# Tile 4 of a fused attention and two MLPs: the deviation between two GpSimd products, a scan ahead of solu, another loop order in the first h, and a normalise in two halves

## The diff under test

It does five things. On GpSimd, in step 4, the inverse deviation of tile 2 moves from behind the last operation of the step to between the product of k and the product of r, and the product of k waits for g alone. On VectorE, in `first_steps`, `find_max(2)` goes ahead of `decay_to_end(2, 2)`; `lnt_lo_part(4, 0, 1)` and `decay_to_end(4, 0)` go ahead of `make_solu(4, 0)`; and `normalise(4, 0)` goes ahead of `sum_factors(4, 0)`. `normalise` is two instructions of 512 columns in all steps, and TensorE's first four transposes wait for the first of them, the other four for the second. In `mlp1_block` TensorE waits for the second half of `lnt_lo` in the middle of the block, and not ahead of it. In the first h (tile 0) the loop over the thirds of the contraction goes outside of the loop over the two halves of the columns.

```diff
@@ -447,6 +447,11 @@
                                         factors[:, :].unsqueeze(2).to_broadcast([P, HEADS, D]),
                                         ALU.mult).then_inc(bonus_ready, 1)
 
+            def invert_deviation(m):
+                at_least(pool, var_ready, m - 1)
+                nc.gpsimd.tensor_tensor(rstd[:, :], var_eps[:, :], minus_half[:, :],
+                                        ALU.pow).then_inc(rstd_ready, 1)
+
             def step(m, b, c):
                 p = b % 2
                 second = isinstance(m, int) and m == 1
@@ -455,7 +460,8 @@
                 if live(m, 0):
                     at_least(pool, rk_loaded[p], loads_of(b, m, 16))
                     early = isinstance(m, int) and m < B
-                    if early:
+                    apart = isinstance(m, int) and m <= B
+                    if apart:
                         pool.wait_ge(g_ready, m + 1)
                     else:
                         at_least(pool, q_ready, m + 1)
@@ -466,7 +472,9 @@
                         nc.gpsimd.tensor_tensor(k, k, g_sb[0:ROWS, :, 2:C + 2], ALU.mult).then_inc(k_ready, 1)
                         if second:
                             make_bonus(m, p)
-                        if early:
+                        if isinstance(m, int) and m == B:
+                            invert_deviation(m)
+                        if apart:
                             pool.wait_ge(q_ready, m + 1)
                         nc.gpsimd.tensor_tensor(r, r, q_sb[0:ROWS, :, 0:C], ALU.mult).then_inc(kr_ready, 1)
                     at_least(pool, vrk_loaded[p], loads_of(b, m, 16))
@@ -485,10 +493,8 @@
                         gv_lo_part(m)
                 if isinstance(m, int) and m == 3:
                     w_mid_lo_part(0)
-                if live(m, 2):
-                    at_least(pool, var_ready, m - 1)
-                    nc.gpsimd.tensor_tensor(rstd[:, :], var_eps[:, :], minus_half[:, :],
-                                            ALU.pow).then_inc(rstd_ready, 1)
+                if live(m, 2) and not (isinstance(m, int) and m == B):
+                    invert_deviation(m)
                 if isinstance(m, int) and TILES - B <= m < TILES:
                     gv_first_hi(m - (TILES - B))
                     gv_first_lo(m - (TILES - B))
@@ -684,8 +690,10 @@
 
             def normalise(m, b):
                 at_least(dve, rstd_ready, m - 1)
-                nc.vector.tensor_scalar(solus[b % 2], solus[b % 2], neg_mean[:, :], rstd[:, :],
-                                        ALU.add, ALU.mult).then_inc(ln_ready, 1)
+                for half in range(2):
+                    part = solus[b % 2][:, half * HALF:(half + 1) * HALF]
+                    nc.vector.tensor_scalar(part, part, neg_mean[:, :], rstd[:, :],
+                                            ALU.add, ALU.mult).then_inc(ln_ready, 1)
 
             def w_in_lo_part(k):
                 dve.wait_ge(w_in_hi_made, k + 1)
@@ -781,8 +789,8 @@
                 w_in_lo_part(2)
                 mask_scores(2)
                 sum_factors(1, 1)
+                find_max(2)
                 decay_to_end(2, 2)
-                find_max(2)
                 decay_from_start(2, 2)
                 keep_y(2)
                 invert_sum(2)
@@ -813,15 +821,15 @@
                 w_mid_lo_part(2)
                 w_mid_lo_part(3)
                 invert_sum(4)
+                lnt_lo_part(4, 0, 1)
+                decay_to_end(4, 0)
                 make_solu(4, 0)
-                lnt_lo_part(4, 0, 1)
                 update_state(4, 0)
                 x_lo_part(4)
-                decay_to_end(4, 0)
                 decay_from_start(4, 0)
                 decay_state(4, 0)
+                normalise(4, 0)
                 sum_factors(4, 0)
-                normalise(4, 0)
 
             def step(m, b, c):
                 p = b % 2
@@ -931,21 +939,21 @@
                     last = nc.tensor.transpose(lnt_ps[:, j * P:(j + 1) * P], solus[b % 2][:, k * P:(k + 1) * P], ident[:, :])
                 last.then_inc(lnt_done, 1)
 
-            def mlp1_block(b, j, i):
+            def mlp1_block(b, j, i, second_half=0):
                 pair = (b // 2 - 2 + b % 2) % 2
                 at_least(pe, yt_kept, i - (0, 2, 1)[j])
                 bank = mlp1_banks[j]
                 for k in range(KF1):
+                    if k == KF1 // 2:
+                        at_least(pe, lnt_lo_ready, second_half)
                     cols = slice(j * P, (j + 1) * P)
                     last = three_pass(bank[:, 0:2 * P], w_mid_hi[:, k, cols], w_mid_lo[:, k, cols],
                                       lnt_hi[pair][:, k, :, :], lnt_lo[pair][:, k, :, :], k == 0, k == KF1 - 1)
                 last.then_inc(mlp1_done, 1)
 
             def mlp1_part(n, b, c):
-                if b % 2 == 1:
-                    at_least(pe, lnt_lo_ready, 2 * n - 2)
                 for j, i, *_ in mlp1_blocks(b, c):
-                    mlp1_block(b, j, i)
+                    mlp1_block(b, j, i, 2 * n - 2 if b % 2 else 0)
 
             def w_in_product(n):
                 at_least(pe, x_lo_ready, n)
@@ -953,17 +961,24 @@
                     at_least(pe, solu_ready, n - 1)
                 else:
                     at_least(pe, squares_done, n - 1)
-                for f in range(2):
+                def part(f, j):
                     cols = slice(f * HALF, (f + 1) * HALF)
+                    return three_pass(h_ps[:, cols], x_hi[:, j, :], x_lo[:, j, :],
+                                      w_in_hi[:, j, cols], w_in_lo[:, j, cols], j == 0, j == KD - 1)
+
+                if isinstance(n, int) and n == 1:
                     for j in range(KD):
-                        if isinstance(n, int) and n == 1:
-                            pe.wait_ge(w_in_lo_made, j + 1)
-                        last = three_pass(h_ps[:, cols], x_hi[:, j, :], x_lo[:, j, :],
-                                          w_in_hi[:, j, cols], w_in_lo[:, j, cols], j == 0, j == KD - 1)
+                        pe.wait_ge(w_in_lo_made, j + 1)
+                        for f in range(2):
+                            last = part(f, j)
+                else:
+                    for f in range(2):
+                        for j in range(KD):
+                            last = part(f, j)
                 last.then_inc(h_done, 1)
 
             def transpose_ln_first(n, b, c):
-                at_least(pe, ln_ready, n - 1)
+                at_least(pe, ln_ready, 2 * n - 3)
                 at_least(pe, lnt_lo_ready, 2 * n - 4)
                 if b % 2 == 0:
                     for _, i, *_ in mlp1_blocks((b - 1) % B, c if b else c - 1)[1:]:
@@ -972,6 +987,7 @@
 
             def transpose_ln_second(n, b):
                 at_least(pe, lnt_lo_ready, 2 * n - 3)
+                at_least(pe, ln_ready, 2 * n - 2)
                 transpose_ln(b, 1)
 
             def scores(n, b):
@@ -1051,23 +1067,19 @@
                         transpose_ln_second(n, b)
                     if ramp:
                         keep_warm(KEEP_WARM // 2)
-                blocks = mlp1_blocks(b, c)
-                if b % 2 == 1 and blocks and state_ends(n):
-                    at_least(pe, lnt_lo_ready, 2 * n - 2)
+                blocks = [(j, i, 2 * n - 2 if b % 2 else 0) for j, i, *_ in mlp1_blocks(b, c)]
                 if state_ends(n):
-                    mlp1_block(b, *blocks[0][0:2])
+                    mlp1_block(b, *blocks[0])
                     blocks = blocks[1:]
                 if live(n, 0):
                     transpose_y(n)
                     if ramp and n < B - 1:
                         keep_warm(KEEP_WARM // (1 if n == 0 else 2))
-                if b % 2 == 1 and blocks and not state_ends(n):
-                    at_least(pe, lnt_lo_ready, 2 * n - 2)
                 if isinstance(n, int) and n == 3:
                     for q in range(2):
                         pe.wait_ge(w_mid_lo_made[q], KF1 // 2)
-                for j, i, *_ in blocks:
-                    mlp1_block(b, j, i)
+                for block in blocks:
+                    mlp1_block(b, *block)
 
             def gate_or_value(which, n, p, f):
                 if which == 0:
```

## What the kernel has to compute

```python
for t in range(S):                                   # attention, B=4, H=8, S=768, D=48
    cur = einsum('bhd,bhe->bhde', u[None] * kt, vt)
    y[:, :, t] = einsum('bhd,bhde->bhe', rt, state + cur)
    state = wt[:, :, :, None] * state + einsum('bhd,bhe->bhde', kt, vt)
x = y.transpose(0, 2, 1, 3).reshape(3072, 384)
h = x @ w_in                                         # first MLP, 384 -> 1024 -> 384
e = exp(h - max(h)); sm = e / (sum(e) + 1e-9)
solu = h * sm
ln = (solu - mean(solu)) / sqrt(var(solu) + 1e-6) * g_ln
x = ln @ w_out
gate = sigmoid(x @ w_gate)                           # second MLP, 384 -> 1536 -> 384
out = (gate * (x @ w_val)) @ w_out2
```

## Where the time went without the edit

| | |
|---|---|
| device time, median of three runs | 830.13 us |
| the profiled execution's own time | 828.56 us |
| span of that execution | 826.8 us |
| TensorE (PE) busy | 810.4 us, 98% of the span |
| VectorE (DVE) busy | 404.0 us, 49% |
| ScalarE (ACT) busy | 247.6 us, 30% |
| GpSimd (POOL) busy | 187.7 us, 23% |
| TensorE's share of the chain that ended last | 92% |
| mean granted TensorE clock | 0.996 of full speed |

### Its profile

How to read it: one execution, slowest core, us unless ns; L and a number is a source line. 1 busy time by engine, 2 the same in 40 slices (tenths; PEclk the granted TensorE clock), 3 DMA queues, 4 the chain that set the end, 5 groups by cost and what they waited for, 6 DMA issues and landing times.

```text
span 826.8 us, 12717 instructions
## 1 busy us (share of the span) xinstructions
PE 810.4 (98%) x4976; PEld 728.0 (88%) x4976; DVE 404.0 (49%) x627; ACT 247.6 (30%) x465; POOL 187.7 (23%) x208
## 2 busy tenths in 40 slices
PE   7989999999999999999999999999999999999998
PEld 6878998999999998889888888888888888888887
DVE  7978778778778777642233222223222322322222
ACT  2452343433334333352232222212122222212212
POOL 7653554545436357420000000000000000000000
PEclk9999999999999999999999999999999999999999
DMA  9532252342433425141010101101010101001001
GB/s 283 172 114 79 85 155 88 101 146 78 139 107 110 161 92 161 49 134 43 16 38 1 40 3 36 38 1 39 0 38 0 38 0 38 0 0 39 1 1 39
DMA packets 27169, 55.81 MB, mean 67 GB/s; under 512 B 2560, under 2 KB 16000, under 8 KB 27136
## 3 DMA queue, kind: packets, MB, share of 16 engines
q1 hardware_dynamic: 27136, 55.35, 21.0%
HBM read 45.90 MB, written 9.44 MB: 67 GB/s over the span
## 4 chain that ended last, share of the span: by engine, by line
PE 92%; DVE 3%; issue 2%; POOL 2%; ACT 1%; DMA 0%; POOLq 0%; ACTq 0%; DVEq 0%
PE out_ps L926 6%; PE out_ps L924 6%; PE gate_ps L925 6%; PE gate_ps L926 6%; PE out_ps L925 6%; PE gate_ps L924 6%; PE val_ps L926 6%; PE val_ps L924 6%; PE val_ps L925 6%; PE y_ps L1009 4%; PE h_ps L924 4%; PE h_ps L926 4%; PE h_ps L925 4%; PE lnt_ps L931 3%; PE mlp_ps L924 2%; PE mlp_ps L926 2%
## 5 line engine op out<-in xcount | busy, mean ns | idle before, releaser
L882 DVE TENSOR_TENSOR prod<-gate,val_ps 128x512 f32<-128x512 f32 x71 | 48.8, 688 | 258.4 <-ACT gate L618 258.4
L618 ACT ACTIVATE gate<-gate_ps 128x512 f32<-128x512 f32 x71 | 42.5, 599 | 277.8 <-PE val_ps L926 277.8
L926 PE MATMUL out_ps<-wo_hi,prod_lo 128*128 128x384 f32 x288 | 97.1, 337 | 0.0
L924 PE MATMUL out_ps<-wo_hi,prod_hi 128*128 128x384 f32 x288 | 97.0, 337 | 0.0
L925 PE MATMUL out_ps<-wo_lo,prod_hi 128*128 128x384 f32 x288 | 96.7, 336 | 0.0
L926 PE MATMUL gate_ps<-y_hi,gv_lo 128*128 128x512 f32 (+1 forms) x219 | 86.0, 393 | 0.0
L925 PE MATMUL gate_ps<-y_lo,gv_hi 128*128 128x512 f32 (+1 forms) x219 | 85.8, 392 | 0.0
L924 PE MATMUL val_ps<-y_hi,gv_hi 128*128 128x512 f32 (+1 forms) x219 | 84.7, 387 | 0.0
L926 PE MATMUL val_ps<-y_hi,gv_lo 128*128 128x512 f32 (+1 forms) x219 | 84.6, 386 | 0.0
L924 PE MATMUL gate_ps<-y_hi,gv_hi 128*128 128x512 f32 (+1 forms) x219 | 84.6, 386 | 0.0
L925 PE MATMUL val_ps<-y_lo,gv_hi 128*128 128x512 f32 (+1 forms) x219 | 84.6, 386 | 0.0
(11 more groups left out here) (109 smaller groups left out, 1679.4 us busy)
## 6 DMA issues: line engine op xcount, KB each, us to landing
vrk_sb<-in_vrk SPq DMA_DIRECT2D x24, 576.0 KB, 6.0
rk_sb<-in_rk SPq DMA_DIRECT2D x24, 448.0 KB, 4.2
wq_sb<-in_w SPq DMA_DIRECT2D x24, 227.5 KB, 2.8
y_scratch<-yt_sb SPq DMA_DIRECT2D x36, 128.0 KB, 3.5
y_raw<-y_scratch SPq DMA_DIRECT2D x6, 768.0 KB, 4.3
gv_raw<-in_w_gate_val SPq DMA_DIRECT2D x20, 192.0 KB, 5.9
out<-out_sb SPq DMA_DIRECT2D x5, 768.0 KB, 3.5
wo_raw<-in_w_out SPq DMA_DIRECT2D x1, 2304.0 KB, 8.7
```

Of the source, the lines that this page charges most:

```text
L618: nc.scalar.activation(gate[:, i, :], gate_ps[i][:, :], ACT.Sigmoid).then_inc(gate_ready, 1)
L882: nc.vector.tensor_tensor(prod[:, i, :], gate[:, i, :], val_ps[i][:, :], ALU.mult).then_inc(prod_ready, 1)
L924: nc.tensor.matmul(out_ap, hi, w_hi, start=first, stop=False)
L926: return nc.tensor.matmul(out_ap, lo, w_hi, start=False, stop=last)
```

## A guess before measuring

TensorE, 98% busy, was taken to bound the kernel. 4.0 us at the transposes of tile 2, less about 0.5 us given back, plus 0.1 us from the first h, gave 826.4 us, between 825.2 and 828.3.

## Measured

New time over old: 1.0039, so close to no change.

The kernel became slower: median 832.53 us (831.44 to 833.87, nine runs) against 829.45 us (828.24 to 830.38, nine runs) for the kernel before, a ratio of 1.0039 with a 95% interval of 1.0030 to 1.0049. That is 3.2 us, between 2.5 and 4.1. The profiled execution of the kernel after took 833.87 us, the longest of its nine; its span is 832.0 us against 826.8, so this pair of traces shows 5.2 us and not 3.2.

What follows compares the result with a forecast made beforehand.

Steps and rivals of the forecast that it cites:

- the strongest way to no gain: First h ends earlier, TensorE idles, its clock falls, w lands late, scores wait longer: all gain given back, about 830.5 us.
- the other loop order: In the first h: it ends some 1.5 us earlier, but gains only 0.1 us.
- VectorE's scans set the next step there: After the first h: VectorE's scans, not the earlier end of h, set the next step, leaving 0.1 us.
- The step that failed for tile 4: GpSimd, tile 4's step: deviation at about 56.7 us, product of r at 58.2, near its old end of 58.37.
- its 4.0 us: Transposes of tile 2: they begin at 59.9 us without a wait, against 63.92, so 4.0 us earlier.
- the 2.0 ahead of the block with w_mid: TensorE's wait for lnt_lo's second half: block begins 2.0 us earlier, most moving into a new wait before tile 4's scores.
- The clock's fall around these waits stays about as it was: TensorE's waits around tile 4's scores and tile 2's transposes: the clock falls there about as before; no size given.
- The load that held the scan of g in the forecast: VectorE, tile 4: scan waits for w, issued at 48.74, 2.9 us long; begins about 51.6, solu about 52.9.
- 0.5 given back: Step after tile 4's: VectorE catches up less than TensorE and gives back about 0.5 us.
- Split normalises lie off the path: Normalises in two halves: they lie off the path; no size given.

## Looking back

### Why the prediction was wrong

**The main cause of the loss is the first h: it ends earlier, and TensorE then stands still long enough for its clock to fall.** The forecast was a gain of 3.7 us, the outcome a loss of 3.2. The prediction named this as the strongest way to no gain, at about 830.5 us, but put the other loop order at a gain of 0.1 us. With the loop order and the earlier maximum of tile 0 as the only changes the kernel took 832.64 us, 1.0037 times the kernel before, as much as the whole change (1.0039). TensorE waits 2.3 us for y of tile 1, and from 28 to 36 us its granted clock is 0.58 of 2.4 GHz, so most of that runs at 1.2. With ten more matmul calls in that wait, which only keep TensorE busy, the clock stayed at 1.00, the scores of tile 3 began 2.8 us earlier, and the kernel took 829.41 us, 1.0006 times the kernel before. The mean clock of the whole execution says the same: 0.989 to 0.994 in each of the five without these matmuls, 0.996 to 0.998 in each of the ten with them, and 0.993 to 0.998 in the kernel before. So the clock is the larger part, and the wait that let it fall costs little by itself; with the clock kept, the earlier end of the first h is worth about nothing, as forecast. The Trainium skill, page "TensorE: Matmul & The Clock Gate", section "What's actually happening", says that the clock has two levels and follows how busy the engine has lately been; the trace agrees, with 0.43 us from one matmul of 512 columns to the next at the lower level and 0.23 at the upper.

**"VectorE's scans set the next step there" was right, but the scan was not the length it had.** With the maximum moved ahead of the scan of g, GpSimd's product of k started 0.1 us ahead of the scan of q, and the scan took 2.17 us and not 1.24. With the maximum alone put back behind the scan of g in the whole change, the scan of q took 1.62 us, TensorE's wait was 1.5 us and not 2.3, and the scores of tile 9 began 3.2 us earlier than with the whole change.

**The step that failed for tile 4 is the move on GpSimd, which was not made.** The prediction reckoned with a product of k released by g at once, a deviation at about 56.7 us and a product of r at 58.2, and drew its 4.0 us from them. GpSimd's step 4 runs inside its device loop, where the changed branch cannot be taken: the product of k waited for q until 58.97 us, the product of r ended at 61.52, and the deviation, still last, at 65.45. Even taken back by the 3.4 us of delay that came in ahead of tile 4, that is a deviation at about 62 us, where it was before. TensorE kept a wait of 2.2 us there and got a new one of 2.3 ahead of the scores, in the place of the 2.0 ahead of the block with w_mid. So what VectorE's order alone gave was small: with the first h put back as before, the scores of tile 9 began 0.9 us earlier than in the kernel before, and the kernel took 1.0013 times the time before (0.9999 to 1.0027). "The clock's fall around these waits stays about as it was" failed as well: in the whole change the clock was 0.50 from 64 to 72 us, in the kernel before 0.67 from 52 to 56 and 0.62 from 64 to 68.

**The load that held the scan of g in the forecast was another tile's.** The prediction let the scan of tile 4, put ahead of solu, wait for a load of w issued at 48.74 us and so begin at 51.6, and solu at 52.9. That load is the sixth, that for tile 5; the fifth, for tile 4, was issued at 37.26 us. With the move made, in the kernel described next, the scan began 1.7 us after tile 5's load was issued and 0.9 us ahead of its landing. Counted from the scores of tile 3, solu then began 1.7 us later than before and not 2.9, and the scores of tile 4 came after 17.3 us and not 18.5.

**Once the move was made the path for tile 4 was the one forecast, but that the total fits is in part luck.** With the first h as before and GpSimd's step 4 written out, so that the move took effect, the kernel took 825.59 us against 828.87, 0.9964 times (0.9952 to 0.9976). That is 4.1 us below the same kernel without the move by the ratios, 5.0 by the medians; the forecast was 4.0 for the transposes, less 0.5 given back. (Its terms add up to 826.5 us and not 826.4.) Three terms were off and made up for each other. The load cost nothing, and the clock did not fall at all but stayed at 1.00 from 52 to 76 us, so the transposes came 5.4 us earlier, counted from the scores of tile 3, and by tile 9 that trace is 6.9 us ahead of the kernel before. Against this, the 0.5 us given back was too small: the steps behind the loop took 3.3 us more in that trace and the tail 0.4, for the reasons named next, as far as they are known. No run had the move together with the new first h, so the forecast 826.4 us for the whole was not tried.

**"Split normalises lie off the path" failed behind the loop.** There x of the next tile waits on VectorE behind the normalise. With two halves GpSimd's subtraction runs between them, and the normalise takes 1.84 us and not 0.97. TensorE waits 0.95 us twice for what comes behind it, and the steps from 315 us to the second phase are 1.78 us longer. That and a tail 1.1 us longer, whose cause stays open, take back the 1.1 us which the loop gains behind tile 9 and leave the rest of the change without a gain. In three of the five traces with the normalise in two halves the clock falls there as well, to 0.79 over 8 us, and these steps take another 1.6 us; in none of the three traces without it does it fall.

### What to carry to other kernels

Ending a product earlier helps only if something stands behind it to be done: look at what the engine does in the time won, and at its clock, before counting any of it. Before a term hangs on a transfer, count the transfers and see which tile the row belongs to. A branch on a step's number acts only on the engines that write that step out; look, for each engine, where its device loop begins, and check in the trace that the order did change. And cutting an instruction of VectorE in two let GpSimd in between here (1.84 us against 0.97), so look at what stands behind the second half.

### What was not expected of the hardware

A stand of TensorE of 1.54 us at about 26 us was followed by a fall of the clock (0.84 of full speed from 28 to 36 us), while the kernel before shows none behind its short stands near 20 us (1.0 us at most) and its clock is 1.00 there. Traces with the same work behind the loop also differ: with the normalise in two halves the clock was 0.79 over 8 us there in three traces (from 344 us in two, from 336 in the faster third) and 1.00 in two, which is worth about 1.6 us to one execution. And the 26 executions of the kernel before that ran beside the first experiments had mean clocks from 0.993 to 0.998 and took 826.3 to 830.5 us, so one trace against another can mislead by as much as this change is worth. And the same scan takes 1.24, 1.62 or 2.17 us by how much of a GpSimd product it meets.
